# An attention and two-layer expert kernel on one core: weight loads moved later, the spread halves in one bank, two token differences on GpSimd, a root moved behind a copy

## The chip, the cores and the metric

The kernel runs on one core of one Trainium2 chip. The time is device microseconds (us) of that core. Three runs of the kernel before took 935.78, 935.91 and 937.32 us; the median, 935.91 us, is what the changed kernel is compared with. One further execution was profiled, and all rows below come from it.

The core has TensorE (PE, matmuls; its weight loads are a row of their own, PEld), VectorE (DVE), ScalarE (ACT), GpSimd (POOL) and SyncE (SP, which here only issues DMAs). Each engine works through its own instructions in order and waits on semaphores.

## The reference

Three stages follow one another on 2304 tokens (4 batches of 576) and 512 features. All data is float32.

```python
# q, k, v: (4, 8, 576, 64)
scores = scale * np.matmul(q, k.transpose(0, 1, 3, 2))
mask_local = (rel >= 0) & (rel < 32)                       # heads 0 to 3
mask_strided = (rel >= 0) & (pos[None] % 32 == pos[:, None] % 32)   # heads 4 to 7
attn = softmax(np.where(masks, scores, -1e9))
x = (attn @ v) -> tokens x 512

rms = np.sqrt(np.mean(x * x, axis=-1, keepdims=True) + 1e-06)
xn = x / rms * rms_g
g = xn @ w_gate                       # 512 -> 1536
x = (g * sigmoid(g) * (xn @ w_val)) @ w_out      # 1536 -> 512

h = x @ w_in                          # 512 -> 2048
out = (np.maximum(h, 0) ** 2) @ w_out2           # 2048 -> 512
```

## The kernel before

**Attention** runs as 48 steps (`ATTENTION`), 12 for each batch; the text calls them steps t = 0 to 47, and s is t modulo 12. A step works on one group: two heads and one or two blocks of query rows. On TensorE step t does four things in this order: the scores of group t (a mask matmul, L518, then q times k, L521), the transposes of the probabilities of group t - 2 (L533), the product with v of group t - 3 (L545), and the transposes of the output of group t - 4 (L556) into the bank `xT_ps`. VectorE takes the row maximum (L935), subtracts it (L939), and divides by the row sum (L947 to L955). ScalarE does the exponential (L743) and the copies from PSUM (L721, L729, L735). GpSimd squares and adds for the norm (L442, L449).

**The norm of a batch** comes one batch later: at s = 7 six one-column matmuls sum the squares (L564), ScalarE takes the root (L753), VectorE inverts it in small steps (`newton_part`) and writes a diagonal (L993). At s = 9 (`R_SPREAD`) TensorE spreads the diagonal over all partitions in two halves (L571), the first into `norm_ps`, the second into `xT_ps`, and ScalarE copies both to `rinv_all` (L747). From s = 10 (`R_SCALE`) VectorE scales one feature tile of 576 tokens in each of four steps (L964).

**The two dense layers** run in pairs of 768 tokens as Strassen-like products: a set is 7 products of 6 matmuls (128x384), each float32 operand split in a high part (ScalarE copy) and a low part (a subtraction). The tokens of a pair give operands B11, B21, B22 and the token differences T1, T3, T2, T4. Those of the first pair are made inside the attention: `HIGH_STEP` says after which step ScalarE makes the high part, `LOW_STEP` when GpSimd makes the low part, `TOKEN_STEP` when VectorE makes each half of a difference (L1023). `SET_STEP`, `HIGH_SET_STEP`, `SUMS_STEP` and `OUT_STEP` place the work on the first weights in the same way; SP loads set 0 and both output pieces ahead of step 3, set 1 after step 10 and set 2 after step 23.

Layer one has 18 gated steps n (6 for each pair, a round): two sets (gate and value), and then the down products of the step before (`down2(n - 1, j)`, 24 matmuls for each j), whose four banks VectorE adds into `acc` (`add_bank`, L1066 and L1068) before TensorE may use them again. ScalarE copies the first product of each set (`copy_first`, L842), which VectorE needs for its sums (`combine`, L1058), and applies tanh (L865). In the last step of a round VectorE also makes the low parts of T2 and T4 for the next round (L1011). Layer two has 24 squared steps of one set and one down product each.

The order is written out by hand: each engine's instructions stand in the order of the code, the tables of steps decide what is put between the attention steps, and semaphores do the rest.

## Time and profile before

| | |
|---|---|
| median of three runs | 935.91 us |
| profiled execution, its own time | 938.71 us |
| its span in the trace | 936.6 us |
| TensorE busy | 913.7 us (98%) |
| weight loads busy | 892.0 us (95%) |
| VectorE busy | 716.3 us (76%) |
| ScalarE busy | 508.2 us (54%) |
| GpSimd busy | 713.9 us (76%) |
| HBM read / written | 69.20 MB / 4.72 MB |

The span is what the trace covers; the profiled execution's own time is 2.1 us longer. Shares are means over the whole span: the attention fills the first 127 us, the two dense layers the rest. A slice of the page is 23 us wide; its line of TensorE's granted clock shows nine tenths or more in 39 of the 40 slices and eight tenths in one, so shorter stretches at a lower clock have to be looked for in the trace.

### The profile page before, as it was taken

How to read it: one execution, taken by the hardware profiler on the slowest of the kernel's cores; microseconds unless marked ns; L12 is line 12 of the kernel's file. 1: busy time of each engine (PE TensorE's matmuls, PEld its weight loads, DVE VectorE, ACT ScalarE, POOL GpSimd, SP SyncE). 2: the span in 40 equal slices, each digit the busy share in tenths (PEclk: the TensorE clock that was granted, in tenths of full speed). 3: DMA queues.
4: the chain of work that ended last, by engine and by line, in shares of the span. 5: the costliest groups of instructions: out<-in, count | busy, mean ns of one | idle time of the engine just before them, and what ended most of it. 6: DMA issues, size and time to landing. Idle time of an engine off the chain costs nothing.

```text
span 936.6 us, 15691 instructions
## 1 busy us (share of the span) xinstructions
PE 913.7 (98%) x5458; PEld 892.0 (95%) x5458; DVE 716.3 (76%) x1352; ACT 508.2 (54%) x972; POOL 713.9 (76%) x887
## 2 busy tenths in 40 slices
PE   8999998999999999999999999999999999999998
PEld 6878788999989999989999999999999999999998
DVE  5888987888888888788888787765677756655555
ACT  3667665444435444435444455756675657565642
POOL 2554567999989999989999968786778776767651
PEclk9999998999999999999999999999999999999999
DMA  6554302222222222222222212222223222242211
GB/s 197 170 154 118 114 15 68 68 69 68 68 68 68 69 68 68 68 68 70 68 68 68 79 57 68 68 68 69 68 68 135 69 68 69 68 135 68 68 46 68
DMA packets 39534, 74.93 MB, mean 80 GB/s; under 512 B 4512, under 2 KB 6432, under 8 KB 39456
## 3 DMA queue, kind: packets, MB, share of 16 engines
q1 hardware_dynamic: 38944, 73.46, 26.1%
q8 instruction: 44, 0.72, 0.3%
q10 hardware_dynamic: 512, 0.48, 0.2%
q14 instruction: 34, 0.28, 0.1%
HBM read 69.20 MB, written 4.72 MB: 79 GB/s over the span
## 4 chain that ended last, share of the span: by engine, by line
PE 87%; DVE 7%; issue 3%; ACT 1%; DMA 1%; SPq 0%; DVEq 0%; ACTq 0%
PE bank L600 80%; PE bank L521 2%; PE bank L545 2%; DVE xa_lo L1011 1%; DVE rowmax L935 1%; PE bank L533 1%; DMA k_sb<-kT 1%; DVE acc L1068 1%; DVE acc L964 1%; PE bank L556 1%; PE bank L518 1%; DVE h_lo L1073 1%; DVE acc L1023 1%; DVE hid L1093 0%; DVE hid L1058 0%
## 5 line engine op out<-in xcount | busy, mean ns | idle before, releaser
L600 PE MATMUL bank<-xa_hi,w_hi 128*128 128x384 f32 x728 | 245.7, 337 | 4.3 <-ACT p_sb L842 3.8
L600 PE MATMUL bank<-xa_hi,w_lo 128*128 128x384 f32 x728 | 244.3, 336 | 0.0
L600 PE MATMUL bank<-xa_lo,w_hi 128*128 128x384 f32 x728 | 244.2, 335 | 0.0
L600 PE MATMUL bank<-h_hi,w2o_hi 128*128 128x384 f32 x672 | 225.6, 336 | 4.8 <-DVE acc L1068 4.8
L600 PE MATMUL bank<-h_hi,w2o_lo 128*128 128x384 f32 x672 | 224.6, 334 | 0.0
L600 PE MATMUL bank<-h_lo,w2o_hi 128*128 128x384 f32 x672 | 224.5, 334 | 0.0
L396 POOL TENSOR_TENSOR w2o_lo<-raw_w,w2o_hi 128x256 fp32r<-128x256 f32 x168 | 140.6, 861 | 107.0 <-ACT w2o_hi L780 107.0
L396 POOL TENSOR_TENSOR w_lo<-s_raw,w_hi 128x256 fp32r<-128x256 f32 x240 | 185.8, 804 | 6.9 <-ACT w_hi L792 6.9
L1068 DVE TENSOR_TENSOR acc<-bank,acc 128x384 f32<-128x384 f32 x288 | 157.1, 552 | 38.6 <-PE bank L600 37.3
L396 POOL TENSOR_TENSOR w_lo<-raw_w,w_hi 128x256 fp32r<-128x256 f32 x156 | 127.2, 839 | 31.0 <-ACT w_hi L788 31.0
L600 PEld LDWEIGHTS bank<-xa_hi,w_hi 128*128 128x128 f32 x728 | 137.4, 189 | 6.8 <-ACT p_sb L842 4.1
L600 PEld LDWEIGHTS bank<-xa_lo,w_hi 128*128 128x128 f32 x728 | 137.5, 189 | 0.0
L600 PEld LDWEIGHTS bank<-xa_hi,w_lo 128*128 128x128 f32 x728 | 137.4, 189 | 0.0
L600 PEld LDWEIGHTS bank<-h_hi,w2o_hi 128*128 128x128 f32 x672 | 126.1, 188 | 7.4 <-DVE acc L1068 7.3
L600 PEld LDWEIGHTS bank<-h_lo,w2o_hi 128*128 128x128 f32 x672 | 126.1, 188 | 0.1
L600 PEld LDWEIGHTS bank<-h_hi,w2o_lo 128*128 128x128 f32 x672 | 126.1, 188 | 0.0
L1058 DVE TENSOR_TENSOR hid<-bank,u_sb 128x384 f32<-128x384 f32 x126 | 70.0, 555 | 51.7 <-PE bank L600 49.8
L1073 DVE TENSOR_TENSOR h_lo<-hid,h_hi 128x384 fp32r<-128x384 f32 x168 | 98.3, 587 | 0.0
L842 ACT ACTIVATE p_sb<-bank 128x384 f32<-128x384 f32 x60 | 29.2, 487 | 122.4 <-PE bank L600 122.4
L792 ACT ACTIVATE w_hi<-s_raw 128x1024 fp32r<-128x1024 f32 x60 | 63.4, 1056 | 49.4 <-POOL s_raw L417 47.9
L865 ACT ACTIVATE hid<-gated 128x384 f32<-128x384 f32 x54 | 28.4, 526 | 87.3 <-DVE gated L1058 86.2
L875 ACT ACTIVATE h_hi<-hid 128x384 fp32r<-128x384 f32 x72 | 37.8, 526 | 69.3 <-DVE hid L1093 69.1
(81 smaller groups left out, 1545.0 us busy)
## 6 DMA issues: line engine op xcount, KB each, us to landing
raw_w<-weights SPq DMA_DIRECT2D x204, 256.0 KB, 2.6
q_sb<-qT SPq DMA_DIRECT2D x15, 288.0 KB, 3.1
k_sb<-kT SPq DMA_DIRECT2D x30, 144.0 KB, 3.7
v_sb<-v_local SPq DMA_DIRECT2D x8, 390.0 KB, 4.3
out<-acc SPq DMA_DIRECT2D x2, 1536.0 KB, 6.6
v_sb<-v_strided SPq DMA_DIRECT2D x8, 325.0 KB, 3.9
out<-acc SPq DMA_DIRECT2D x2, 384.0 KB, 2.5
out<-acc SPq DMA_DIRECT2D x4, 192.0 KB, 1.9
```

Of the source, the lines that this page charges most:

```text
L396: op = nc.gpsimd.tensor_tensor(lo[:, cols], raw[:, cols], hi[:, cols].bitcast(F32), ALU.subtract)
L518: nc.tensor.matmul(ps[0:g.nq, 0:g.nb * g.nk], idb[0:g.nq, 0:g.nq], mask, start=True, stop=False, skip_group_check=True)
L521: last = nc.tensor.matmul(ps[0:g.nq, 2 * t * g.nk:2 * (t + 1) * g.nk].rearrange("p (h k) -> p h k", k=g.nk), q_sb[:, g.slot, g.q0[t]:g.q0[ ...
L545: last = nc.tensor.matmul(o_ps[(s + 1) % ring][0:g.nq, m * VW:(m + 1) * VW], probsT[0:g.nk, s % 2, m * g.nq:(m + 1) * g.nq], v_sb[0:g.nk, ...
L600: mm = nc.tensor.matmul(ps[:, 0:width], w[:, col:col + P], x, start=(first and p == 0), stop=(last and p == 2), skip_group_check=True)
L792: nc.scalar.activation(w2_hi[:, m % 2, 6 * P:], s_raw[:, :, :].rearrange("p s f -> p (s f)"), ACT.Copy).then_inc(s_hi_done, 1)
L842: nc.scalar.activation(p1_sb[:, :], up_ps[0][:, 0:TB], ACT.Copy).then_inc(p1_copied, 1)
L865: nc.scalar.activation(hid2[:, tile, :], gate, ACT.Tanh, scale=0.5).then_inc(tanh_done, 1)
L875: nc.scalar.activation(h2_hi[:, n % 2, tile, :], hid2[:, tile, :], ACT.Copy).then_inc(h2_hi_done, 1)
L1058: nc.vector.tensor_tensor(out, bank[:, 0:TB], other, ALU.add).then_inc(combined, 1)
L1068: nc.vector.tensor_tensor(to, ps, to, ALU.add).then_inc(out_added, 1)
L1073: nc.vector.tensor_tensor(h2_lo[:, n % 2, tile, :], hid2[:, tile, :], h2_hi[:, n % 2, tile, :].bitcast(F32), ALU.subtract).then_inc(h2_rea ...
```

## The change

It has six parts.

1. **Weight loads.** SP loads set 0 after step 6, set 1 after step 15, set 2 after step 27, and the two output pieces after steps 18 and 19 (`LOAD_SET_STEP`, `LOAD_OUT_STEP`). GpSimd's work on sets 0 and 1 moves from steps 4 and 17 to 8 and 20, ScalarE's from 5, 7 and 18, 20 to 9, 11 and 21, 23.
2. **Spread halves.** Both go through `norm_ps`, the first in step s = 9, the second in s = 10, behind a wait for the copy of the first. `xT_ps` is left to the transposes. Scaling starts at s = 11 with two tiles and goes on with one in each of the next two steps.
3. **Token differences.** GpSimd makes T1 (step 38) and T3 (step 39). VectorE makes both halves of T2 in step 44 and of T4 in step 47. The high and low parts of T3, T2 and T4 move to steps 41/42, 45/45 and 48/48; the low part of T4 stands behind the loop, ahead of the last squares.
4. **The last root.** In gated step 0 ScalarE no longer takes the root of batch 3 with its two table loads behind the high parts; it does so in step 1, behind the first `copy_first`. VectorE's first two small inversion steps come a little later.
5. **Round ends.** In the last gated step of a round the low part of T4 no longer stands between the first four bank adds but behind all eight.
6. A wait for the earlier copies is added ahead of the sums of squares, since they now share the bank with the second half.

```diff
-HIGH_STEP = {26: B11, 27: B21, 38: B22, 40: T1, 42: T3, 44: T2, 46: T4}
-LOW_STEP = {27: B11, 28: B21, 38: B22, 41: T1, 42: T3, 44: T2, 46: T4}
-TOKEN_STEP = {38: (T1, 0), 39: (T1, 1), 40: (T3, 0), 41: (T3, 1), 42: (T2, 0), 43: (T2, 1), 44: (T4, 0), 45: (T4, 1)}
-SET_STEP, HIGH_SET_STEP, SUMS_STEP, OUT_STEP = {4: 0, 17: 1}, {5: 0, 18: 1}, {7: 0, 20: 1}, {29: 0, 31: 1}
+HIGH_STEP = {26: B11, 27: B21, 38: B22, 40: T1, 41: T3, 45: T2, 48: T4}
+LOW_STEP = {27: B11, 28: B21, 38: B22, 40: T1, 42: T3, 45: T2, 48: T4}
+POOL_TOKEN_STEP, DVE_TOKEN_STEP = {38: T1, 39: T3}, {44: T2, 47: T4}
+LOAD_SET_STEP = {6: 0, 15: 1, 27: 2}
+SET_STEP, HIGH_SET_STEP, SUMS_STEP, OUT_STEP = {8: 0, 20: 1}, {9: 0, 21: 1}, {11: 0, 23: 1}, {29: 0, 31: 1}
+LOAD_OUT_STEP = {18: 0, 19: 1}
-R_SSQ, R_SPREAD, R_SCALE = 7, 9, 10
+R_SSQ, R_SPREAD, R_SCALE = 7, 9, 11
@@ sync
-            load_set(0)
-            for c in range(C2):
-                load_out(0, c)
             for t in range(GPU, ATTENTION):
                 load_units(*divmod(t, GROUPS))
-                if t - 6 in SET_STEP:
-                    load_set(SET_STEP[t - 6] + 1)
+                if t in LOAD_SET_STEP:
+                    load_set(LOAD_SET_STEP[t])
+                if t in LOAD_OUT_STEP:
+                    load_out(0, LOAD_OUT_STEP[t])
@@ gpsimd
+            def combine_tokens(e):
+                pool.wait_ge(normed, KC * 2)
+                if e == T3:
+                    pool.wait_ge(t_done, 2)
+                left, right, kept = {T1: (T3, B11, B11), T3: (B22, T3, B22)}[e]
+                pool.wait_ge(op_ready, 2 * (kept + 1))
+                for k in range(2):
+                    nc.gpsimd.tensor_tensor(operand(0, e)[:, k, :], operand(0, left)[:, k, :], operand(0, right)[:, k, :],
+                                            ALU.subtract).then_inc(t_done, 1)
...
+            low_operand(LOW_STEP[ATTENTION])
             square(B - 1, 2)
@@ tensor
                 pe.wait_ge(squares, SQUARES * batch)
+                if batch > 1:
+                    pe.wait_ge(spread_copied, 2 * (batch - 1))
...
                 if s == R_SPREAD and not start:
                     spread_half(batch, 0, norm_ps)
-                    pe.wait_ge(xT_stored, GROUPS * batch + s - LAG_X)
-                    spread_half(batch, 1, xT_ps)
+                if s == R_SPREAD + 1 and not start:
+                    pe.wait_ge(spread_copied, 2 * batch - 1)
+                    spread_half(batch, 1, norm_ps)
                 if (s >= LAG_X or not start) and not (drain and s >= LAG_X):
-                    if s == R_SPREAD and not start:
-                        pe.wait_ge(spread_copied, 2 * batch)
@@ scalar
-                if s == R_SPREAD and not start:
-                    copy_spread(batch - 1, 0, norm_ps)
-                    copy_spread(batch - 1, 1, xT_ps)
+                if s in (R_SPREAD, R_SPREAD + 1) and not start:
+                    copy_spread(batch - 1, s - R_SPREAD, norm_ps)
...
                 if n:
                     copy_first(m)
+                if n == NORM_STEP:
+                    norm_step(B - 1, R_SSQ)
+                    act.wait_ge(root_done, B)
+                    nc.scalar.activation(unused[:, :], root[:, :], ACT.Tanh)
...
-                if n == 0:
-                    norm_step(B - 1, R_SSQ)
-                    act.wait_ge(root_done, B)
-                    nc.scalar.activation(unused[:, :], root[:, :], ACT.Tanh)
@@ vector
-                if b >= 0 and k < KC:
-                    scale_batch(b, (k,))
+                if b >= 0 and k < KC - 1:
+                    scale_batch(b, (0, 1) if k == 0 else (k + 1,))
...
-                if t in TOKEN_STEP:
-                    combine_tokens(0, *TOKEN_STEP[t])
+                if t in DVE_TOKEN_STEP:
+                    for k in range(2):
+                        combine_tokens(0, DVE_TOKEN_STEP[t], k)
...
                     low_hidden(n, i)
-                    if i in (1, 2) and begun_operands(n)[2]:
-                        next_operand(n, False, i - 1)
...
+                if begun_operands(n)[2]:
+                    both_halves(n, False)
```

How three engines' rows move is shown here; line numbers are those of each kernel.

TensorE around the spread of batch 0, steps 21 and 22 (s = 9 and 10), before. `diag,ones` is the spread, `cf_sb,o_sb` the transposes of outputs.

```order
L545 MATMUL bank<-v_sb,probsT 126x65 x4
L571 MATMUL bank<-diag,ones 128x288 x2
L556 MATMUL bank<-cf_sb,o_sb 128x96 x2
L518 MATMUL bank<-mask_sb 126x504
L521 MATMUL bank<-k_sb,q_sb 126x252 x2
L533 MATMUL bank<-cf_sb,probs 72x72 x2
```

The same place now, up to the transposes of step 22:

```order
L559 MATMUL bank<-v_sb,probsT 126x65 x4
L587 MATMUL bank<-diag,ones 128x288
L570 MATMUL bank<-cf_sb,o_sb 128x96 x2
L532 MATMUL bank<-mask_sb 126x504
L535 MATMUL bank<-k_sb,q_sb 126x252 x2
L547 MATMUL bank<-cf_sb,probs 72x72 x2
...
L587 MATMUL bank<-diag,ones 128x288
L570 MATMUL bank<-cf_sb,o_sb 128x126 x2
```

The second spread matmul has moved one step down, and the transposes behind the first no longer share a bank with either.

ScalarE from the end of gated step 0 into step 1, before. `h_hi` are the high parts of step 0, `w_hi` those of weight set 3, `p_sb` is the copy of the first product of set 2, `hid<-gated` the first tanh of step 1.

```order
L875 ACTIVATE h_hi<-hid 128x384 x4
L753 ACT_TABLE_LOAD
L753 ACTIVATE root<-ms 96x6
L879 ACT_TABLE_LOAD
L879 ACTIVATE unused<-root 96x6
L788 ACTIVATE w_hi<-raw_w 128x512
L788 ACTIVATE w_hi<-raw_w 128x256
L792 ACTIVATE w_hi<-s_raw 128x1024
L842 ACTIVATE p_sb<-bank 128x384
L865 ACTIVATE hid<-gated 128x384
```

And now:

```order
L894 ACTIVATE h_hi<-hid 128x384 x4
L802 ACTIVATE w_hi<-raw_w 128x512
L802 ACTIVATE w_hi<-raw_w 128x256
L806 ACTIVATE w_hi<-s_raw 128x1024
L856 ACTIVATE p_sb<-bank 128x384
L768 ACT_TABLE_LOAD
L768 ACTIVATE root<-ms 96x6
L874 ACT_TABLE_LOAD
L874 ACTIVATE unused<-root 96x6
L884 ACTIVATE hid<-gated 128x384
```

The four instructions of the root have moved past the weights and the copy, and stand right ahead of the tanh.

VectorE in the down products of the last step of round 1 (n = 5), before and now. `acc<-bank,acc` frees a bank of the down products, `xa_lo` is the low part of T4.

```order
L1068 TENSOR_TENSOR acc<-bank,acc 128x384
L1073 TENSOR_TENSOR h_lo<-hid,h_hi 128x384
L1011 TENSOR_TENSOR xa_lo<-acc,xa_hi 128x384
L1068 TENSOR_TENSOR acc<-bank,acc 128x384
L1073 TENSOR_TENSOR h_lo<-hid,h_hi 128x384
L1011 TENSOR_TENSOR xa_lo<-acc,xa_hi 128x384
L1068 TENSOR_TENSOR acc<-bank,acc 128x384
L1073 TENSOR_TENSOR h_lo<-hid,h_hi 128x384
L1068 TENSOR_TENSOR acc<-bank,acc 128x384 x4
```

```order
L1082 TENSOR_TENSOR acc<-bank,acc 128x384
L1087 TENSOR_TENSOR h_lo<-hid,h_hi 128x384
L1082 TENSOR_TENSOR acc<-bank,acc 128x384
L1087 TENSOR_TENSOR h_lo<-hid,h_hi 128x384
L1082 TENSOR_TENSOR acc<-bank,acc 128x384 x4
L1026 TENSOR_TENSOR xa_lo<-acc,xa_hi 128x384 x2
```

The two low halves no longer stand ahead of the third and the fourth bank.

## Rows read from the trace of the kernel before

**Rows 1.** Waits of TensorE, 0 to 160 us: total, times, longest (us).

```profile
PE bank L600 <- ACT p_sb L842: 3.8, 1, 3.8
PE bank L518 <- DMA k_sb<-kT: 3.0, 2, 2.3
PE bank L556 <- DVE o_sb L955: 2.7, 5, 1.1
PE bank L545 <- issue: 1.8, 4, 0.9
PE bank L556 <- ACT rinv_all L747: 1.5, 3, 0.5
```

**Rows 2.** Waits of TensorE, 160 to 400 us, then 400 to 700 us.

```profile
PE bank L600 <- DVE acc L1068: 2.1, 3, 0.8
...
PE bank L600 <- DVE acc L1068: 2.6, 4, 0.7
```

**Rows 3.** Chain of waits: start, us, what; the load, then the spread.

```profile
5.48 6.75 DMA k_sb<-kT
...
56.90 0.42 ACT rinv_all L747
```

**Rows 4.** The page's DMA issues: count, size, us to landing.

```profile
raw_w<-weights SPq DMA_DIRECT2D x204, 256.0 KB, 2.6
```

**Rows 5.** Stretches: busy us of PE, PEld, DVE, ACT, POOL; clock, DMA share, GB/s.

```profile
0.00:9.40 9.40, 7.63 (x33) 6.43 (x34) 3.29 (x6) 1.91 (x2) 1.26 (x5) 1.00 0.76 211
...
12.30:15.70 3.40, 3.38 (x15) 2.71 (x15) 1.15 (x2) 0.49 (x1) 1.20 (x2) 0.53 0.99 324
...
154.00:159.00 5.00, 4.95 (x15) 4.95 (x16) 4.07 (x9) 1.01 (x4) 3.50 (x6) 0.50 0.53 161
...
171.04:262.40 91.36, 91.34 (x524) 90.52 (x523) 78.57 (x134) 41.22 (x77) 88.52 (x105) 1.00 0.24 70
...
405.22:411.17 5.95, 4.61 (x24) 3.94 (x24) 5.95 (x11) 2.17 (x4) 5.87 (x7) 1.00 0.16 42
```

**Rows 6.** TensorE in order of time: scores of steps 3, 28, 34, 40, 46.

```profile
12.32 0.44 PE L518 MATMUL bank<-mask_sb 96*96 96x512 bf16 x1 [2.32 <-DMA k_sb<-kT]
...
72.33 0.38 PE L518 MATMUL bank<-mask_sb 96*96 96x512 bf16 x1
...
88.69 0.38 PE L518 MATMUL bank<-mask_sb 126*126 126x504 bf16 x1
...
102.58 0.38 PE L518 MATMUL bank<-mask_sb 96*96 96x512 bf16 x1
...
121.42 0.38 PE L518 MATMUL bank<-mask_sb 126*126 126x504 bf16 x1
```

**Rows 7.** Groups by form, 0 to 130 us: count, busy us, mean ns.

```profile
L456 POOL TENSOR_TENSOR xa_lo<-acc,xa_hi 128x384 fp32r<-128x384 f32 x14 | 15.0, 1089 | 17.1 <-ACT xa_hi L819 17.1
...
L1023 DVE TENSOR_TENSOR acc<-acc 128x384 f32<-128x384 f32 x8 | 5.3, 665 | 0.0
```

**Rows 8.** ScalarE, GpSimd and TensorE in order of time, around the root.

```profile
148.83 1.28 ACT L753 ACT_TABLE_LOAD   x1
150.13 0.21 ACT L753 ACTIVATE root<-ms 96x6 f32<-96x6 f32 x1
...
153.53 0.47 ACT L842 ACTIVATE p_sb<-bank 128x384 f32<-128x384 f32 x1
...
148.93 0.93 POOL L417 TENSOR_TENSOR s_raw<-raw_w,s_raw 128x256 f32<-128x256 f32 x1
...
154.05 0.69 PE L600 MATMUL bank<-xa_hi,w_hi 128*128 128x384 f32 x1 [3.79 <-ACT p_sb L842]
```

**Rows 9.** The page's group of the tanh.

```profile
L865 ACT ACTIVATE hid<-gated 128x384 f32<-128x384 f32 x54 | 28.4, 526 | 87.3 <-DVE gated L1058 86.2
```

**Rows 10.** VectorE, then TensorE, in the last step of round 2.

```profile
406.38 1.09 DVE L1011 TENSOR_TENSOR xa_lo<-acc,xa_hi 128x384 fp32r<-128x384 f32 x1
...
407.99 0.44 PE L600 MATMUL bank<-h_hi,w2o_hi 128*128 128x384 f32 x1 [0.66 <-DVE acc L1068]
```

More of the change, by code:

```diff
@@ L477, in _ @@
                     low_out(0, OUT_STEP[t])
+                if t in POOL_TOKEN_STEP:
+                    combine_tokens(POOL_TOKEN_STEP[t])
                 if t in LOW_STEP:
                     low_operand(LOW_STEP[t])
+            low_operand(LOW_STEP[ATTENTION])
             square(B - 1, 2)
@@ L856, in gated_step @@
                     copy_first(m)
+                if n == NORM_STEP:
+                    norm_step(B - 1, R_SSQ)
+                    act.wait_ge(root_done, B)
+                    nc.scalar.activation(unused[:, :], root[:, :], ACT.Tanh)
+                if n:
                     act.wait_ge(h2_ready, 4 * n)
@@ L1018, in combine_tokens @@
                     dve.wait_ge(t_done, done)
-                else:
-                    dve.wait_ge(normed, KC * 2)
                 left, right, kept = {T1: (T3, B11, B11), T3: (B22, T3, B22), T2: (B22, T1, B22), T4: (B21, T2, B21)}[e]
@@ L1119, in gated_step @@
                 combine(m, U3, u3_sb[:, :], c, u2_sb[:, :])
+                combine(m, C22, gated[:, 3, :], d, u3_sb[:, :])
                 if n == NORM_STEP:
                     newton_part(B - 1, 0)
-                combine(m, C22, gated[:, 3, :], d, u3_sb[:, :])
+                double_silu2(n, 0)
+                double_silu2(n, 1)
                 if n == NORM_STEP:
                     newton_part(B - 1, 1)
-                double_silu2(n, 0)
-                double_silu2(n, 1)
                 combine(m, C21, gated[:, 1, :], b, u3_sb[:, :])
```

## The prediction

> **What bounds the kernel.** I read the page's busy shares first: TensorE is busy for 913.7 of 936.6 us, every other engine for at most 76%. So only two things can shorten the kernel: TensorE's idle time, 22.9 us, and stretches in which its clock is low. Next I read TensorE's waits. Up to 160 us they are 3.8 for the copy `p_sb`, 3.0 for `k_sb`, 2.7 for `o_sb`, 1.8 "issue" and 1.5 for `rinv_all` [rows 1]; in the dense layers seven waits of 2.1 + 2.6 us for VectorE's `acc` [rows 2]. Then the clock: full where the layers run (1.00, 2.4 GHz), but 0.53 and 0.50, the lower level of 1.2 GHz, right behind the two longest gaps [rows 5]. All the change's parts aim at one of these places. Last I read what the other engines have to spare: in eight steady sets, 91.36 us, GpSimd works 88.52 us, VectorE 78.57 and ScalarE 41.22 [rows 5]. GpSimd is the engine to watch.
>
> **Loads.** The second piece of `k_sb` is issued at 5.48 us and lands after 6.75 us [rows 3], while TensorE waits 2.32 us for it [rows 6] and then runs 3.40 us at a clock of 0.53 [rows 5]; at full clock these 3.40 us are 3.40 x 0.53 = 1.8 us of work, so the clock costs 1.6. The whole prize would be 2.3 + 1.6 = 3.9 us. But the change takes away only loads that SP issues behind this piece (`load_set`, `load_out` stand after the loads of steps 1 and 2). By 9.40 us the DMAs had moved 9.40 x 211 = 1.98 MB [rows 5], which by the diff's order is about what stands ahead of the piece (2.0 MB). So it waits mostly for bytes that remain. Against that: a 256 KB load takes 2.6 us as a median [rows 4], so the queue was loaded, and what is issued behind may share bandwidth. Bounds 0 and 3.9; I take 0.4, near the reading that the queue serves in order.
>
> The Trainium skill speaks for the small value (DMA: Bandwidth & Descriptors, Queues, rings and completion order): each DMA engine works through the descriptors of one queue in order and takes turns only between queues. By it a load issued later on SP's own queue delays nothing ahead of it, and this part is worth 0; with fair sharing among all loads it would be worth most of the 3.9. No row here shows the order within a ring by itself.
>
> **Spread in two steps.** TensorE waits three times 0.5 us for `rinv_all` [rows 1], once for each batch 0 to 2, because the transposes of the outputs share the bank with the second half. In the new order the wait for the first copy (0.42 us, [rows 3]) stands a whole step behind it, about 2.6 us, and is over by then. The copy of the second half is not waited for by transposes. Batch 0 lies on the chain of waits there [rows 3], so its 0.5 us and up to 0.2 of restart count: 0.7, bounds 0 and 1.3. Batches 1 and 2 stand in the next term. Scaling starts a step later and does two tiles at once, 2 x 0.5 to 0.7 us of VectorE in a row, and the last `o_sb` there may come late by that.
>
> **Token differences.** From step 28 to 34 TensorE takes 88.69 - 72.33 = 16.36 us; the same steps a batch later, 40 to 46, take 121.42 - 102.58 = 18.84 [rows 6]. They have the same products. What the later batch has on top is VectorE's eight halves, 8 x 0.665 = 5.3 us [rows 7], and their high and low parts; the waits for `o_sb` and the issue gaps [rows 1] lie there. With two of four differences gone from VectorE and the other two moved to steps 44 and 47, I take the 2.5 us as gained, plus 0.8 for batch 1's spread and scaling, 0.7 for batch 2's and 0.2 for high parts that no longer stand ahead of ScalarE's copy of the probabilities, minus 0.6 for the two lumps of VectorE (two tiles in one step; T4 as a whole in step 47): 3.6 us, bounds 2.0 and 4.5. GpSimd's four halves cost 4 x 1.09 us by the nearest row, its own subtraction of this shape, and it stood idle 17.1 us there for ScalarE's high parts [rows 7]. That hides them, if T3 is ready for ScalarE's high part in step 41: GpSimd has about three steps (38 to 40), some 8 us, for 4.4 us of differences and two low parts of 2.2 us, so about 1 us is to spare. Gone, each us late on T3 stops ScalarE's queue, and the copies behind it stop TensorE.
>
> **The root.** Before, ScalarE's queue is: high parts to 148.8, table 148.83 + 1.28, root 150.13, second table, `w_hi` twice, `s_raw`, `p_sb` from 153.53 to 154.00; TensorE restarts at 154.05 after 3.79 us [rows 8] and then has a clock of 0.50 for 5.00 us [rows 5], which costs 2.5. Now `p_sb` comes ahead of the tables. From 148.83 to 150.13 one table takes 1.30 us, so the block of two tables, root and the dummy tanh is 2 x 1.30 + 0.21 + 0.2 = 3.0 us. Without it the copy would end at 151.0, but `w_hi` of `s_raw` needs GpSimd's sum, which ends at 148.93 + 0.93 = 149.86 [rows 8], so I take 151.4. The gap shrinks by 2.65 to about 1.15 us. Gaps of 2.32 and 3.79 were followed by the low clock; I expect 1.15 not to be, from which 2.5 comes back. Then the block of 3.0 us stands ahead of the tanh: two tanh of 0.526 [rows 9] and the products behind them end near 154.35 + 1.0 + 0.6, and TensorE, a full-speed set later at about 154.8, waits 1.1 us with the gated operand's chain and restarts. Net 2.65 + 2.5 - 1.1 - 0.75 (set 2's weights, whose low parts come from GpSimd a low T4 later, and the restart) = 3.3 us. Bounds 0.8 (the clock falls again: 2.65 - 1.1 - 0.75) and 5.1 (2.65 + 2.5, nothing lost behind).
>
> The Trainium skill gives a higher price for a switch of tables (ScalarE: Activation LUTs, What ACT_TABLE_LOAD costs): 1283 ns for the load and about as much for a drain, 2.66 us in all. The trace agrees on the load (1.28 us) and shows 1.30 us to the next instruction, so no drain is seen there. By the page's total the block would take 2.7 us more, all of it now ahead of the tanh, and the root's gain would fall to 0.6 us.
>
> **Round ends.** In the last gated step of a round VectorE's 1.09 us low halves of T4 stand ahead of two of the bank adds, and TensorE waits 0.66 for each [rows 10]. In the 5.95 us around two of them it starts 23 matmuls [rows 5]; at the steady pitch of 91.36 / 524 = 0.174 us these are 4.0 us, so a pair costs 1.9. There are seven such waits [rows 2] and six go (one comes from another cause). By waits alone six are 4.0 us, by the stretch 5.8; I take 6 x 0.87 = 5.2, bounds 3.9 and 5.8. The low part now comes up to 2.2 us later; its product stands last in a set of 42 matmuls, 7.3 us, so it is ready.
>
> **Sum.** 0.4 + 0.7 + 3.6 + 3.3 + 5.2 = 13.2 us. The profiled execution took 938.71 (span 936.6 and 2.1 around it), 2.8 over the median; from it 925.5, from the median 935.9 - 13.2 = **922.7 us**. TensorE's remaining idle time would be about 12 us.
>
> **Rivals.**
> (A) *The start opens as well.* If the loads behind `k_sb` do share its bandwidth, its piece lands about 2.3 us earlier and the clock stays up: 3.9 instead of 0.4, gain 16.7, 919.2 us. For it: DMAs are busy 0.99 at 324 GB/s in 12.30 to 15.70 [rows 5]. Against it: the bytes that stand ahead.
> (B) *Several covers fail.* GpSimd is late for T3 or for set 2's weights, the gap in step 0 stays over 2 us and the clock falls after all (2.5), the start gives nothing (0.4) and half of the 3.6 is lost again behind lumps: 13.2 - 2.5 - 1.1 - 0.4 - 1.8 = 7.4, 928.5 us.
> (C) *The waits only move.* Each wait removed comes back at the next handover, as another engine is as late: within 1.9 us of before. Against it: the engines stand idle for a quarter or more of the time, and the round ends' six waits have a full VectorE only locally.
> (D) *GpSimd becomes the bound in the gated steps; slower.* It works 88.52 / 8 = 11.07 us for each set, TensorE 91.36 / 8 = 11.42 [rows 5]. The changed kernel asks no more of it there, but what one of its operations takes may rise when VectorE's work beside it comes in other places. Over 34 sets GpSimd would have to come to 11.42 + 13.2 / 34 = 11.81 us, 0.74 more, to eat the gain; from there on it is slower. At 12.0 a set, 34 x 0.58 = 19.7 - 13.2 = 6.5 us slower, 942.4. Against it: TensorE itself has no wait for low weights in these stretches now.
>
> **Chances.** Forecast (gain 9.5 to 15.5) 0.62; A 0.15; B 0.14; C 0.04; D 0.05. About 0.2% (1.9 us) is what a measurement can tell from no change. Faster is forecast, A and B, 0.91; same 0.04; slower 0.05. The range goes from 917.5 (A and a little more at the round ends) to 928.5 (B's middle), which leaves about 0.17 outside.
>
> **What would show each step.** The scores of step 3 start at about 12 us still, after a wait of about 2 us for `k_sb` (A: no wait, full clock). No wait for `rinv_all`. Steps 40 to 46 take 16 to 16.5 us. In gated step 0 the wait for `p_sb` is 1.0 to 1.3 us, the clock 1.00 behind it, and a new wait of about 1 us for the gated operand appears one set later. Of the waits for `acc` one of 0.7 is left. GpSimd stays near 11.1 us a set and TensorE never waits for low weights. Wrong would be: a low clock behind 151 us, a wait of ScalarE for T3 of over 1 us, a second table load that costs TensorE over 2 us, or T4's low part met by TensorE before it is there.

## The result and the profile after

The changed kernel takes 924.94 us (median of four runs, 924.68 to 926.93), the kernel before 935.85 (four runs, 934.52 to 937.32): 10.9 us less, ratio 0.9888 with a 95% interval of 0.9867 to 0.9908. On a second chip it was 925.00 against 937.38, 0.9867 (0.9842 to 0.9892). The profiled execution took 926.93 us with a span of 925.1 us, 11.8 us less than the profiled one before.

The page after: busy time and share of the span, and TensorE's granted clock in 40 slices.

```profile
PE 907.5 (98%) x5458; PEld 889.3 (96%) x5458; DVE 713.4 (77%) x1348; ACT 507.3 (55%) x972; POOL 718.1 (78%) x891
...
PEclk9999999999999999999999999999999999999999
```

TensorE's waits from 0 to 160 us (total, times, longest), the answer to [rows 1]:

```profile
PE bank L532 <- DMA k_sb<-kT: 3.6, 3, 1.8
PE bank L570 <- DVE o_sb L970: 3.2, 5, 1.2
PE bank L615 <- DVE gated L1095: 2.3, 2, 1.6
PE bank L615 <- ACT p_sb L856: 1.8, 1, 1.8
...
PE bank L615 <- POOL w_lo L397: 1.0, 1, 1.0
...
PE bank L559 <- issue: 0.3, 1, 0.3
```

`gated` and `u_sb` are sums that VectorE makes of TensorE's products and by which it frees a bank; `w_lo` is the low part of a weight set. The 3.8 us for `p_sb` are 1.8, the issue gaps 0.3, and `rinv_all` is gone from the list. The waits for `k_sb` and `o_sb` have grown, from 3.0 to 3.6 and from 2.7 to 3.2 us. New are 2.3 us for `gated` and 1.0 us for GpSimd's `w_lo`. Behind 160 us the list is empty: none of the seven waits for `acc` of [rows 2] is left. TensorE is idle for 925.1 - 907.5 = 17.6 us instead of 22.9, so 5.3 of the 11.5 us of span are waits; the rest is time in which TensorE was "busy" at the lower clock or restarting.

Where the time went is read best from the same instruction in both traces. The table follows TensorE's order:

| the same matmul | before | after | earlier by |
|---|---|---|---|
| scores of step 3 | 12.32 | 12.20 | 0.12 |
| scores of step 4 | 16.05 | 14.27 | 1.78 |
| scores of step 21 | 53.02 | 51.23 | 1.79 |
| scores of step 28 | 72.33 | 69.25 | 3.08 |
| scores of step 40 | 102.58 | 98.49 | 4.09 |
| scores of step 46 | 121.42 | 113.22 | 8.20 |
| first product of set 0 | 127.40 | 119.44 | 7.96 |
| first product of set 2 | 145.86 | 141.10 | 4.76 |
| the matmul behind the wait for `p_sb` | 154.05 | 147.35 | 6.70 |
| first product of set 3 | 159.68 | 152.32 | 7.36 |
| first down product of step 0 | 167.02 | 161.76 | 5.26 |
| ahead of and behind the end of round 1 | 260.01, 285.90 | 254.78, 278.44 | 5.23, 7.46 |
| the same, round 2 | 400.62, 434.18 | 393.15, 424.66 | 7.47, 9.52 |
| the same, round 3 | 540.61, 566.40 | 531.03, 554.95 | 9.58, 11.45 |
| last matmul | 933.35 | 921.90 | 11.45 |

Three gains stand in it (1.8 at the start, 6.2 in the attention, 6.2 at the round ends) and one loss: between set 0 and set 2 the kernel gives back 3.2 us of what the attention had won, and the place of the root, from set 2 to the first down product, nets 5.26 - 4.76 = 0.5 us.

TensorE's rows of the changed kernel at these places (start, us, what, wait before it):

```profile
12.20 0.39 PE L532 MATMUL bank<-mask_sb 96*96 96x512 bf16 x1 [1.78 <-DMA k_sb<-kT]
...
14.27 0.38 PE L532 MATMUL bank<-mask_sb 96*96 96x512 bf16 x1
...
98.49 0.38 PE L532 MATMUL bank<-mask_sb 96*96 96x512 bf16 x1
...
113.22 0.38 PE L532 MATMUL bank<-mask_sb 126*126 126x504 bf16 x1
...
122.92 0.43 PE L570 MATMUL bank<-cf_sb,o_sb 126*128 126x126 f32 x2 [1.18 <-DVE o_sb L970]
...
131.48 0.41 PE L615 MATMUL bank<-xa_hi,w_hi 128*128 128x384 f32 x1 [0.71 <-DVE gated L1095]
...
141.10 0.41 PE L615 MATMUL bank<-xa_hi,w_hi 128*128 128x384 f32 x1 [0.96 <-POOL w_lo L397]
...
147.35 0.44 PE L615 MATMUL bank<-xa_hi,w_hi 128*128 128x384 f32 x1 [1.82 <-ACT p_sb L856]
...
152.32 0.41 PE L615 MATMUL bank<-xa_hi,w_hi 128*128 128x384 f32 x1 [1.55 <-DVE gated L1095]
153.83 0.44 PE L615 MATMUL bank<-xa_hi,w_hi 128*128 128x384 f32 x1 [0.22 <-DVE gated L1072]
```

And three stretches of it (busy us of PE, PEld, DVE, ACT, POOL; granted clock, DMA share, GB/s):

```profile
12.20:15.70 3.50, 3.50 (x27) 2.92 (x28) 2.11 (x6) 1.36 (x3) 0.00 (x0) 1.00 0.37 111
...
153.83:158.00 4.17, 4.17 (x15) 4.17 (x16) 3.35 (x8) 3.90 (x7) 3.12 (x5) 0.59 0.00 0
...
171.00:262.00 91.00, 90.91 (x522) 89.97 (x521) 77.93 (x131) 40.77 (x75) 86.08 (x102) 1.00 0.23 70
```

The stretch behind step 3's scores runs at 1.00 where it was 0.53 [rows 5]. The slow stretch behind the root has not gone but moved: it was 154 to 159 us at 0.50, right behind the gap of 3.79 us; now it is 153.8 to 158 us at 0.59, behind the two waits for `gated`. GpSimd is busy 86.08 of 91.00 us in the steady sets, 0.946 against 0.969 before: rival D found nothing there.

### The profile page after: what moved, and what is told of

It is laid out like the page before. It is cut to its first block, busy times and chain, and to the rows that moved or that the text cites. A ratio compares the mean times of both kernels' runs of the same rounds, so it can differ in the third digit from the quotient of the medians.

```text
span 925.1 us, 15692 instructions
## 1 busy us (share of the span) xinstructions
PE 907.5 (98%) x5458; PEld 889.3 (96%) x5458; DVE 713.4 (77%) x1348; ACT 507.3 (55%) x972; POOL 718.1 (78%) x891
## 4 chain that ended last, share of the span: by engine, by line
PE 90%; DVE 4%; POOL 2%; issue 2%; DMA 1%; ACT 1%; SPq 0%; DVEq 0%; POOLq 0%; ACTq 0%
PE bank L615 82%; PE bank L535 3%; PE bank L559 2%; PE bank L547 1%; DMA k_sb<-kT 1%; DVE rowmax L950 1%; PE bank L532 1%; POOL sq L450 1%; DVE acc L979 1%; PE bank L570 1%; POOL xa_lo L467 1%; DMA raw_w<-weights 0%; PE bank L587 0%; DVE o_sb L970 0%; PE bank L580 0%
## 5 line engine op out<-in xcount | busy, mean ns | idle before, releaser
L397 POOL TENSOR_TENSOR w_lo<-s_raw,w_hi 128x256 fp32r<-128x256 f32 x240 | 187.7, 811 | 2.8 <-ACT w_hi L806 2.8
```

The costliest lines, as they stand in the source:

```text
L397: op = nc.gpsimd.tensor_tensor(lo[:, cols], raw[:, cols], hi[:, cols].bitcast(F32), ALU.subtract)
```

## Why the root's place and the handover gave little

ScalarE of the changed kernel from the copy `p_sb` to the first tanh:

```profile
146.82 0.47 ACT L856 ACTIVATE p_sb<-bank 128x384 f32<-128x384 f32 x1
147.31 1.28 ACT L768 ACT_TABLE_LOAD   x1
148.61 0.21 ACT L768 ACTIVATE root<-ms 96x6 f32<-96x6 f32 x1
148.83 1.28 ACT L874 ACT_TABLE_LOAD   x1
150.13 0.21 ACT L874 ACTIVATE unused<-root 96x6 f32<-96x6 f32 x1
150.24 0.51 ACT L884 ACTIVATE hid<-gated 128x384 f32<-128x384 f32 x1
```

The block takes 150.24 - 147.31 = 2.93 us, as forecast (3.0), and all of it stands ahead of the tanh, for which TensorE waits 1.55 us. The instruction behind a table load starts 1.30 us after the load does, so a switch costs 1.30 us here. The Trainium skill (ScalarE: Activation LUTs, What ACT_TABLE_LOAD costs) gives 1283 ns for the load, which agrees, and some 1380 ns of drain, which no row shows.

VectorE, ScalarE and GpSimd of the changed kernel between the end of the attention and set 3:

```profile
118.50 2.08 DVE L979 SCALAR_TENSOR_TENSOR acc<-acc,cf_sb,rinv_all 128x576 f32<-128x576 f32 x2
120.51 1.62 DVE L1036 TENSOR_TENSOR acc<-acc 128x384 f32<-128x384 f32 x2
...
128.88 0.69 ACT L774 ACTIVATE sq<-acc 128x576 f32<-128x576 f32 x1 [2.60 <-POOL sq L450]
...
123.14 2.82 POOL L467 TENSOR_TENSOR xa_lo<-acc,xa_hi 128x384 fp32r<-128x384 f32 x2 [1.90 <-ACT xa_hi L833]
...
129.65 1.87 POOL L450 TENSOR_TENSOR sq<-sq 128x288 f32<-128x288 f32 x2 [0.80 <-ACT sq L774]
...
137.63 3.21 POOL L397 TENSOR_TENSOR w_lo<-s_raw,w_hi 128x256 fp32r<-128x256 f32 x4
141.66 1.14 POOL L413 TENSOR_TENSOR s_raw<-raw_w 128x256 f32<-128x256 f32 x1 [0.81 <-DMA raw_w<-weights]
```

VectorE's two lumps, 3.6 us in a row, hold up the division of the next output (TensorE waits 1.18 us for `o_sb` there). The second lump is T4, so it also holds up T4's high part on ScalarE and behind it T4's low part on GpSimd, which waits 1.90 us. Then GpSimd takes over: T4's low part, the squares of the last batch, the weights of set 2 and of set 3 follow one another from 123 to 151 us with 1.6 us of pause. That row of work holds ScalarE's copy of the squares (2.60 us) ahead of the first tanh, behind which TensorE waits 0.71 us for `gated`; it sets when set 2 may start (0.96 us for `w_lo`, where the kernel before waited 0.16) and when ScalarE gets the sum it needs ahead of `p_sb`. So of 2.7 us more of waits between set 0 and set 2, 1.2 are VectorE's lumps and 1.5 are GpSimd's row. TensorE is 8 us earlier at the end of the attention, GpSimd's row only 2.8 to 4.7, and what is over is lost.

## The experiments

Five kernels undo one part of the change each, six make other edits to the changed kernel, and one is the changed kernel again. The changed kernel stands at 924.94 and 925.00 us in its two measurements; medians are compared with that. Only the root early, T4 on GpSimd and both were run beside it on one chip; for the others how much of a few tenths is the chip stays open. The kernel before took 935.20 to 937.38 us as the median of each series, the changed kernel the same within 0.1 us in two of them, so the times themselves are compared and not the ratios.

**The changed kernel again**, on one chip with three of the kernels below (the root earlier still, T4 on GpSimd, and both).

> The changed kernel once more, beside the next three on one chip: 924.9 us, 10.9 us under the kernel before.

925.00 us (924.27 to 926.18), before 937.38. Its trace shows that the start is not the same from one execution to the next (next experiment).

**The loads back where they were**: `load_set(0)` and both `load_out` ahead of the loop, sets 1 and 2 and the work on sets 0 and 1 in their old steps.

```diff
+            load_set(0)
+            for c in range(C2):
+                load_out(0, c)
-LOAD_SET_STEP = {6: 0, 15: 1, 27: 2}
-SET_STEP, HIGH_SET_STEP, SUMS_STEP, OUT_STEP = {8: 0, 20: 1}, {9: 0, 21: 1}, {11: 0, 23: 1}, {29: 0, 31: 1}
+LOAD_SET_STEP = {10: 1, 23: 2}
+SET_STEP, HIGH_SET_STEP, SUMS_STEP, OUT_STEP = {4: 0, 17: 1}, {5: 0, 18: 1}, {7: 0, 20: 1}, {29: 0, 31: 1}
```

> The changed kernel with the weight loads, and the work on sets 0 and 1, where they were before. The changed kernel took 924.9 us. Theory (clock): the moved loads do not land the second piece of k_sb earlier (12.11 against 12.23 us), but the wait of TensorE that ends on it is 1.8 instead of 2.3 us long and the clock stays up; with the loads back the wait is about 2.3 us again, the clock falls behind it and the start of step 4 comes 1.8 us later: 926.7 us. Rival (the prediction's term): the loads are worth 0.4 us, the kept clock has another cause: 925.3 us, and steps 3 to 4 take 2.1 us here too.

925.34 us (924.64 to 926.05): 0.3 us, and the ranges overlap. The theory fell. TensorE's scores of steps 3 and 4 with the loads back:

```profile
12.00 0.39 PE L533 MATMUL bank<-mask_sb 96*96 96x512 bf16 x1 [1.63 <-DMA k_sb<-kT]
...
14.08 0.38 PE L533 MATMUL bank<-mask_sb 96*96 96x512 bf16 x1
```

The same two in the second trace of the changed kernel, whose loads are moved:

```profile
12.23 0.63 PE L532 MATMUL bank<-mask_sb 96*96 96x512 bf16 x1 [2.39 <-DMA k_sb<-kT]
...
15.77 0.38 PE L532 MATMUL bank<-mask_sb 96*96 96x512 bf16 x1
```

With the old loads the wait is short and the clock stays (2.08 us from step 3 to 4), with the new ones it is long and the clock falls (3.54 us). In the fourteen traces of this study step 3 starts between 11.5 and 12.6 us whatever the loads are; where one wait for `k_sb` was 2.05 to 2.39 us long the stretch behind it ran at the lower level (before, the second trace of the changed kernel, the one with the old spread, and, at step 1, the one with the root early), where the longest was 1.02 to 1.82 us it did not. How the waiting is split between steps 1 and 3 differs by execution. So the 1.7 us that the pair of traces shows from step 3 to 4 is a property of the two executions, and the moved loads are worth 0 to 0.3 us.

**The root back behind the high parts of step 0.**

```diff
-                if n == NORM_STEP:
-                    norm_step(B - 1, R_SSQ)
-                    act.wait_ge(root_done, B)
-                    nc.scalar.activation(unused[:, :], root[:, :], ACT.Tanh)
...
+                if n == 0:
+                    norm_step(B - 1, R_SSQ)
+                    act.wait_ge(root_done, B)
+                    nc.scalar.activation(unused[:, :], root[:, :], ACT.Tanh)
```

> The changed kernel with the last root and its table loads back behind the high parts of gated step 0. Theory (the price was only moved): what the move gives at the copy p_sb (gap 3.8 to 1.8 us and no slow stretch behind it) is taken back one set later by waits of 1.8 us for gated and a slow stretch; undoing it costs 0 to 1 us: 925.4 us, with a gap of 3 to 4 us ahead of the third set's second product and a low clock behind it. Rival (the prediction's term): the move is worth 3.3 us, 928.2 us.

924.73 us (924.33 to 925.33): no loss at all, so the prediction's term of 3.3 us fell. The theory's price (0 to 1 us) held, the gap of 3 to 4 us that it rested on did not come. The kernel's ScalarE rows say why:

```profile
142.25 1.28 ACT L768 ACT_TABLE_LOAD   x1
...
143.77 1.28 ACT L894 ACT_TABLE_LOAD   x1
...
145.18 0.92 ACT L802 ACTIVATE w_hi<-raw_w 128x512 fp32r<-128x512 f32 x2
146.01 1.04 ACT L806 ACTIVATE w_hi<-s_raw 128x1024 fp32r<-128x1024 f32 x1
146.95 0.47 ACT L856 ACTIVATE p_sb<-bank 128x384 f32<-128x384 f32 x1
```

In the kernel before, the high parts ended at 148.8 and GpSimd's sum at 149.86 [rows 8]: the block outlasted the sum. With the other parts of the change in place, ScalarE is done with the high parts 6.6 us earlier, at 142.2, and GpSimd's sum only 4.1 us, at 145.8. The block now lies in the wait for the sum, and `p_sb` is copied at 146.95 instead of 146.82 us. The gap is 1.97 us (1.82 in the changed kernel), and no wait for `gated` at set 3 is left. A stretch at the lower clock stands behind the gap all the same (columns as above):

```profile
148.30:151.50 3.20, 3.20 (x11) 3.20 (x10) 2.54 (x7) 0.90 (x2) 3.20 (x5) 0.50 0.75 243
```

Half of these 3.2 us is lost, and still this kernel takes 18.76 us from the first product of set 2 to the first down product, against 20.66 and 18.64 in the two traces of the changed kernel. The second of those has no slow stretch there, but waits 0.78 us for `w_lo` at set 3.

**The root earlier still**: the same block ahead of the high parts of step 0, where ScalarE waits for VectorE.

```diff
+                if n == 0:
+                    norm_step(B - 1, R_SSQ)
+                    act.wait_ge(root_done, B)
+                    nc.scalar.activation(unused[:, :], root[:, :], ACT.Tanh)
                 for i, tile in enumerate(HIDDEN_ORDER[1]):
                     act.wait_ge(hidden, 4 * n + i + 1)
```

> The changed kernel with the last root and its two table loads ahead of the high parts of gated step 0, where ScalarE waits 2.1 us for VectorE and then 2.7 us for GpSimd's sum. Theory (3.0 us of tables fit into these waits): p_sb of set 2 is copied at the same time as now (147 us), the first tanh of step 1 comes 2.9 us earlier, TensorE's waits for gated (1.55 and 0.22 us) and the slow stretch behind them (1.7 us) go: 3.4 us faster, 921.5 us. Rival: GpSimd is the bound there, its low parts of set 3 come at 151.3 us, and only about 1 us is gained: 923.9 us. Second rival: the high parts come too late for VectorE's low parts, no gain: 925 us.

924.31 us (923.94 to 925.37), 0.7 us less than the changed kernel on the same chip, with overlapping ranges: the first rival, about 1 us. From the first product of set 2 to the first down product this kernel takes 18.63 us, the changed kernel in its second trace 18.64. The waits for `gated` at set 3 are gone as planned; but the gap for `p_sb` is 1.85 us (1.39 there), for GpSimd's sum comes no earlier, and 3.2 us behind it run at a clock of 0.50. Three places of the root are thus within a microsecond of each other.

**All token differences on VectorE**, in their old steps, with the high and low parts where they were (`POOL_TOKEN_STEP` empty, T4's low part back in the loop).

> The changed kernel with all eight token halves on VectorE in their old steps, and the high and low parts where they were. Theory (given back at the handover): steps 40 to 46 take about 2 us longer, but GpSimd's low part of T4 is then done before the end of the attention, so the squares and the low weights of set 2 come no later; undoing costs 0.5 to 1.5 us: 926 us. Rival (the prediction's term): 2.5 us or more, 927.5 us.

928.48 us (928.10 to 928.78): 3.5 us, the rival (2.5 us or more). From step 40 to 46 this kernel takes 17.62 us, the changed one 14.73 (98.49 to 113.22). The handover does take a part back: from the first product of set 0 to that of set 2 it takes 19.66 us, the changed kernel 21.66. But that is 2.0 us, not nearly all, and TensorE's waits of this kernel from 100 to 165 us show a new one behind it:

```profile
PE bank L614 <- DVE u_sb L1070: 2.1, 1, 2.1
```

At the end of round 1 one wait of 0.70 us for `acc` is back as well, the seventh of [rows 2]; no other trace of the changed kernel or its edits has it with the round ends as they are now.

**The spread in one step**: both halves in step s = 9, the second in the bank of the transposes, with the wait for both copies ahead of them, and one scaled tile a step from s = 10.

> The changed kernel with both spread halves in step s = 9, the second in the bank of the transposes again, and one scaled tile a step from s = 10. Theory: batch 0 loses 1.3 us (steps 21 to 28), batch 1 about 0.8, and of batch 2 nothing, since the end of the attention waits for GpSimd anyway: 927.0 us. Rival (the prediction's terms): 0.7 + 0.8 + 0.7 = 2.2 us, 927.1 us; a value near 925 would say that the spread costs nothing on the path.

926.43 us (925.73 to 928.11): 1.4 us, between the two readings of 2.1 to 2.2 and none. Steps 21 to 28 take 18.70 us there (52.59 to 71.29) and 18.02 in the changed kernel (51.23 to 69.25), so 0.7 us is batch 0. Steps 40 to 46 take 15.95 instead of 14.73 us; with the 2.9 us of the token differences this is the whole of what the change gave there (18.84 to 14.73). A part of it is lost again behind.

**Round ends as before**: the low halves of T4 between the bank adds again.

```diff
                     low_hidden(n, i)
+                    if i in (1, 2) and begun_operands(n)[2]:
+                        next_operand(n, False, i - 1)
...
-                if begun_operands(n)[2]:
-                    both_halves(n, False)
```

> The changed kernel with the low halves of T4 back between the bank adds of the last gated step of each round. Theory: the three round ends give 6.2 us, read from the two traces where each of the three places loses 2.2, 2.1 and 1.9 us: 931.2 us, with seven waits for acc again. Rival (the prediction's term): 5.2 us, 930.2 us. Second rival (waits alone): 4 us, 929.0 us.

930.12 us (929.74 to 930.76), 5.1 us more: the prediction's term of 5.2, not my 6.2 from the pair of traces. TensorE's waits of this kernel behind 160 us:

```profile
PE bank L615 <- DVE acc L1082: 4.0, 6, 0.7
```

Six waits of 0.66 us, and in the matmuls' starts against the changed kernel 1.5, 2.1 and 1.9 us at the three places, 5.4 in all: 0.9 for each, as the prediction had it from [rows 5, 10]. The seventh wait of the kernel before stands in the trace of the kernel with all token differences on VectorE.

**T4 on GpSimd**, in step 45, where it waits for 7 us, and its high and low parts in step 47.

```diff
-HIGH_STEP = {26: B11, 27: B21, 38: B22, 40: T1, 41: T3, 45: T2, 48: T4}
-LOW_STEP = {27: B11, 28: B21, 38: B22, 40: T1, 42: T3, 45: T2, 48: T4}
-POOL_TOKEN_STEP, DVE_TOKEN_STEP = {38: T1, 39: T3}, {44: T2, 47: T4}
+HIGH_STEP = {26: B11, 27: B21, 38: B22, 40: T1, 41: T3, 45: T2, 47: T4}
+LOW_STEP = {27: B11, 28: B21, 38: B22, 40: T1, 42: T3, 45: T2, 47: T4}
+POOL_TOKEN_STEP, DVE_TOKEN_STEP = {38: T1, 39: T3, 45: T4}, {44: T2}
```

> The changed kernel with both halves of T4 on GpSimd in step 45, where it waits 7 us, and T4's high and low parts in step 47 instead of behind the loop. Theory (VectorE's lump of 3.7 us and the low part of T4 behind the loop delay the end of the attention and GpSimd's squares): the wait of 1.2 us for o_sb at 122.9 goes, the squares and set 2's low weights come about 1.5 us earlier, and the waits of 0.7 for gated and 1.0 for w_lo shrink: 1.5 to 2.5 us faster, 923 us. Rival: the squares wait for the last output stores alone and nothing moves: 924.9 us.

924.31 us (922.80 to 925.14), 0.7 us less on the same chip, and the ranges overlap. The trace has the expected mechanism: the wait for `o_sb` is 0.34 instead of 1.18 us, the one of 0.71 for `gated` is gone, and from step 46 to set 2 it takes 26.1 us instead of 27.9. So T4 as a lump of VectorE, and not the amount of GpSimd's work, cost 1.8 of the 3.2 us that the changed kernel gives back: here GpSimd does more and its row starts earlier. But new waits (`u_sb` 1.10 us) follow behind.

**Both edits.**

> Both edits (the root early, T4 on GpSimd). If they are independent, the sum of the two gains: about 919.5 us. Rival: GpSimd's low weights bound the stretch in both and the gains do not add: 921.5 us.

922.94 us (922.49 to 923.30), 2.1 us under the changed kernel on the same chip (924.27 to 926.18, no overlap), ratio to the kernel before 0.9844 (0.9820 to 0.9867). More than the sum of the two (1.4), less than either reading (5.5 and 3.5 under 925.0). TensorE's waits from 100 to 165 us:

```profile
PE bank L614 <- DVE u_sb L1071: 1.1, 1, 1.1
PE bank L614 <- POOL w_lo L397: 1.0, 1, 1.0
PE bank L614 <- ACT p_sb L855: 0.9, 1, 0.9
PE bank L614 <- DVE gated L1094: 0.5, 1, 0.5
```

Four short waits for three engines, none over 1.1 us, where the changed kernel had 0.7, 1.0, 1.8, 1.6 and 0.2; and the granted clock is 1.00 over 120 to 165 us, where the kernel with only the root early lost 1.6 us.

**The sums of set 2 early**: GpSimd makes them in step 44 instead of behind the last squares.

```diff
-            def low_in(m):
+            def sums_in(m):
...
+            def low_in(m):
+                if m != 2:
+                    sums_in(m)
...
+                if t == 44:
+                    sums_in(2)
```

> The changed kernel with GpSimd's four sums for weight set 2 (3.5 us) made in attention step 44, where GpSimd waits 7 us, instead of behind the last squares. Theory (GpSimd works without a pause from 123 to 151 us and bounds TensorE there): the waits for w_lo (0.96), p_sb (1.8) and gated or w_lo at set 3 (0.8 to 1.8) shrink; from the first product of set 2 on everything comes 1.0 to 1.7 us earlier and set 3 as much as 3 us: 922.5 us. Rival (set 2 and 3 are held by VectorE's and ScalarE's chain or by the landing of the raw weights): 0.5 us or less, 924.5 us.

926.26 us (926.01 to 930.66), 1.3 us more than the changed kernel (on another chip; the ratios, 0.9910 against 0.9888 and 0.9867, say no gain either): a miss by both readings. The wait for `w_lo` is gone as planned and set 2's `p_sb` gap shrinks to 1.09 us, but two costs come. VectorE now holds up the bank behind (`u_sb`, 2.10 us). And GpSimd's work in step 44 meets the small steps of the inversion on VectorE. These rows of VectorE and GpSimd in this kernel

```profile
109.20 0.18 DVE L998 RECIPROCAL rinv<-root 96x6 f32<-96x6 f32 x1
109.41 0.65 DVE L1001 TENSOR_TENSOR rinv_sq<-rinv 96x6 f32<-96x6 f32 x1
110.09 0.65 DVE L1004 TENSOR_TENSOR rinv_ms<-rinv_sq,ms 96x6 f32<-96x6 f32 x1
...
108.06 1.28 POOL L448 TENSOR_TENSOR sq<-acc 128x288 f32<-128x288 f32 x2
109.31 0.71 POOL L413 TENSOR_TENSOR s_raw<-raw_w 128x256 f32<-128x256 f32 x1
110.00 0.72 POOL L414 TENSOR_TENSOR s_raw<-raw_w 128x256 f32<-128x256 f32 x1
```

stand against these in the changed kernel, where GpSimd's last row ends at 109.61 us, ahead of both products:

```profile
109.49 0.17 DVE L991 RECIPROCAL rinv<-root 96x6 f32<-96x6 f32 x1
109.70 0.16 DVE L994 TENSOR_TENSOR rinv_sq<-rinv 96x6 f32<-96x6 f32 x1
109.90 0.16 DVE L997 TENSOR_TENSOR rinv_ms<-rinv_sq,ms 96x6 f32<-96x6 f32 x1
```

The two products take 0.65 instead of 0.16 us, the diagonal comes a microsecond late, and TensorE waits 1.06 us for it. The reciprocal, which reads one tile, is untouched (0.18 and 0.17 us), though GpSimd works beside it here. By the Trainium skill (SBUF — State Buffer, Who interferes with whom) a VectorE instruction with two inputs in SBUF contends with a GpSimd instruction that reads SBUF, and one with a single input does not, outside the modes that use both ports; the three rows agree. The chain's next step, a TENSOR_SCALAR with one input, takes 0.28 us beside GpSimd and 0.16 in the changed kernel; whether it ran in such a mode no row shows.

**All three edits.**

> The root early, T4 on GpSimd and the sums of set 2 early together. Theory: with GpSimd 3.5 us ahead the root's place should now count too: 920.5 us. Rival: the gains overlap, as the kernel with the first two took 922.9 us: 922.5 us.

925.06 us (923.85 to 927.51), a miss by both readings: 2.1 us more than both edits without the early sums.

**Both edits, and VectorE's low part of B21 later**: from the down products of step 0 to step 1, ahead of the tanh.

```diff
-                    if i < 2 and not begun_operands(n)[2]:
+                    if i < 2 and n and not begun_operands(n)[2]:
                         next_operand(n, False, i)
...
                 if n == NORM_STEP:
+                    both_halves(0, False)
                     newton_part(B - 1, 0)
```

> The kernel with the root early and T4 on GpSimd (922.9 us, ratio 0.9844 to the kernel before), and in gated step 0 VectorE no longer makes the low part of B21 (2.1 us) ahead of the sums of set 2, but in step 1, where it waits 0.6 to 1.5 us for ScalarE's tanh. Theory (in that stretch VectorE's chain ends about as late as GpSimd's, so taking 2 us off VectorE removes the wait of 1.10 us for u_sb and part of the waits for gated behind it): 1 to 1.5 us faster, 921.7 us, ratio about 0.983. Rival (GpSimd's low weights of set 3 are the next bound at once): under 0.4 us, ratio 0.984 to 0.9845.

922.58 us (922.34 to 923.01), ratio 0.9848 (0.9833 to 0.9863): no gain that can be measured, the rival's size. Its cause is another: the wait for `u_sb` is gone, and TensorE waits 1.87 us for `gated` instead of 0.53 and 1.35 us for `p_sb` instead of 0.92.

## Why the prediction was right, and which steps of it were not

The time (922.7 forecast, 924.9 measured, range 917.5 to 928.5) and the way were right. Its terms were not all: a large miss at the root is partly made up by the tokens, which is luck for the sum. By what each part costs when it is undone:

| term | forecast | undone alone | in the pair of traces |
|---|---|---|---|
| loads | 0.4 | 0.3 | 1.8, by execution |
| spread, all batches | 2.2 | 1.4 | with the tokens |
| tokens | 2.1 | 3.5 | 6.2 with the spread, then 3.2 given back |
| root | 3.3 | -0.3 | 0.5 |
| round ends | 5.2 | 5.1 | 6.2 |
| sum | 13.2 | 10.0 | 11.5 |

The 3.6 of the sum are split here into 0.8 + 0.7 for the spread of batches 1 and 2 and 2.1 for the tokens. That the parts undone one by one add up to 10.0 and the change gives 10.9 is no contradiction: they share the same waits.

- **Loads**: the forecast was right and for its reason. `k_sb` landed at 12.11 us instead of 12.23; with the weight loads back behind it, step 3 starts at 12.00 us. They do not delay it. Rival A's clock at the start came by chance in one trace and not in the other.
- **Spread in two steps**: the wait for `rinv_all` is gone for all three batches, as forecast. Batch 0 gave 0.7 us when undone, the value taken. All three batches gave 1.4 where 2.2 were written.
- **Tokens**: the mechanism was right and the term low, 2.1 where undoing them costs 3.5. Steps 40 to 46 took 14.7 us where 16 to 16.5 were written: the comparison with the batch ahead was no lower bound, since that batch still carried its own spread and scaling. The two lumps on VectorE were priced at 0.6 and cost 1.2 as a wait for `o_sb`, and 1.8 up to set 2 with what T4's late low part held up. One of the seven waits for `acc` went with the tokens too.
- **Root**: the step that failed. The 2.65 us taken off the gap, and the 2.5 us of clock behind it, were worked out with the queues as they stood in the trace of before. But the other parts moved them: ScalarE came 6.6 us earlier and GpSimd 4.1, and then the block fits in ScalarE's wait for GpSimd's sum if it is left where it was. The gap was 1.82 us where 1.15 was written. In the profiled execution the price also came in full on the other side (1.55 and 0.22 us for `gated`, where 1.1 was forecast), and the clock fell behind these waits, which the forecast had ruled out: from the start of set 3 to the first down product 2.1 us of the lead went. In the second trace the gap was 1.39 us with no slow stretch, and GpSimd's `w_lo` held set 3 for 0.78. Undone, the part of 3.3 us costs nothing (-0.3). Of the signs of being wrong that the prediction named, the low clock behind 151 us did come in the profiled execution.
- **Round ends**: right in size and by its own working; six waits, 0.9 us each. That the seventh would go as well was not seen.
- **GpSimd** (rival D): it did not become the bound in the steady sets, but it did between 123 and 151 us, which the prediction had named only as a slack of set 2's weights and put at 0.75 us. Together with T4's late start on VectorE it is where the 3.2 us went.
- **What is left**: TensorE's idle time was to fall to about 12 us and fell to 17.6; the waits for `o_sb`, `gated` and `w_lo` were taken too small or not seen.

What stays open: how often TensorE's clock falls in this stretch. It did behind set 3 in one of the two traces of the changed kernel, whose other executions in that series were 1.8 to 2.3 us shorter; with the old loads, and with the old round ends, it fell behind the gap for `p_sb` instead. Open is also whether the moved loads change how often the slow start comes, and how much of the 0.7 us of each single edit is more than scatter.

## What to carry to other kernels

A gain is worked out at the place where it is made, but it is paid out at the next place where another engine's row of work ends last; after summing the terms, carry each engine's lead (here 8 us on TensorE, 3 to 5 on GpSimd, 6.6 on ScalarE) through the following stage and take the smallest. A block moved off a queue is worth nothing if that queue would have waited anyway, and whether it would depends on the other parts of the same change. And one pair of traces does not price a part: undoing it alone, over some runs, took 1.8 us at the start back to 0.3 and 6.2 at the round ends to 5.1.

## What the runs showed of the hardware

- TensorE's clock at the start differs between executions of one kernel: in two traces of the changed kernel, waits of 1.46 and 1.78 us left it at 2.4 GHz, waits of 0.68 and 2.39 us were followed by a stretch at the lower level that cost 1.5 us (3.54 instead of 2.07 us from step 3 to 4). It differs in the dense layers too: a gap of 1.82 us was followed by the full clock in the changed kernel, and gaps of 1.82 to 1.97 us by 2.6 to 3.2 us at 0.50 to 0.52 in four of its edits (the old loads, the old round ends, the root early, the root as before).
- A product on VectorE of six elements in each partition (96x6) took 0.65 instead of 0.16 us with GpSimd beside it, twice in one chain. Not every such meeting costs this: over all traces these small two-input steps take 0.15 to 0.17 us alone and 0.15 to 0.74 beside GpSimd, the TENSOR_SCALAR of the chain 0.16 alone and 0.21 to 0.59 beside it, and the reciprocal 0.17 or 0.18 in either case.
- Two table loads, with a root behind the first and a dummy tanh behind the second, take 2.93 us at three places in ScalarE's row (before, changed, root as before), 1.30 us for each switch.
